# A gated scan ahead of two expert layers: the scan stage with merged halves, a root with scale and bias, and larger transfer pieces

## The diff under test

- ACT: one tanh for both halves of r (1024 columns, written where the decay goes) and one for both halves of i; the exponentials stay separate, as their scale differs by half; one square for both halves.
- The root takes a scale of -0.25 and a bias of 0.25 and reads the squares directly; the DVE pass that subtracted 1 and bounded the result is gone, and the bound is now a maximum inside the DVE multiplication that makes the scan's input.
- PE: the transposes go r, i, x, both halves each, and wait for r, i and x separately; the banks of a pair are neighbours. They write PSUM with a step of n columns, as a load now puts n neighbouring rows (4 KB for n = 4) in one partition.
- POOL: one store for a chunk with 1 KB pieces instead of two with 512 B pieces; the row buffer holds both halves side by side.
- The small constant loads are issued by ACT instead of SyncE (SP), five of them instead of four.
- The last chunk (7 tiles) has a root, an input, scans, row matmuls and copies for each of its two loads, with groups in another order.

The core of the diff, with blank lines, most of the unchanged lines and the declarations of semaphores left out:

```diff
 GATE_C = 8.0
+LEAST_NORM = 0.5e-3
 BIG = 3.0e38
...
         th_i = parts["th"].rearrange("p (b c) -> p b c", b=2)
-        th_r = [xrow[:, :, :].rearrange("p s d -> p (s d)")[:, 0:LW], yout[:, :, :].rearrange("p s d -> p (s d)")]
         rowbuf = w2room[:, 0:CHUNK * HB * RW].rearrange("p (t h c) -> p t h c", h=HB, c=RW)
+        row_logits = [rowbuf[:, :, 0, 0:E], rowbuf[:, :, 1, P:RW]]
+        stored_rows = w2room[:, 0:CHUNK * HB * RW].rearrange("p (t c) -> p t c", c=HB * RW)[:, :, E:E + D]
...
+        LAST_TILES = tiles_of[-1]
+        LAST_GROUPS = [((0, 0), (0, 1), (0, 2)), ((1, 0), (1, 1), (1, 2)), ((0, 3), (0, 4), (0, 5)),
+                       ((1, 3), (1, 4), (1, 5)), ((0, 6), (1, 6))]
+        assert LAST_TILES == 7 and LOAD == 4
         def units_before(s):
...
         def _(sp):
-            sp.dma_start(ap_sb[:, 0, :], a_param.rearrange("(h p) -> p h", p=P),
-                         allow_slow_non_contiguous=True).then_inc(consts_dma, 16)
-            sp.dma_start(turn_gate[:, :, P:P + E], moe_w_gate.rearrange("(h p) e -> p h e", p=P)
-                         ).then_inc(consts_dma, 16)
-            sp.dma_start(emb[:, :], moe2_expert_emb).then_inc(consts_dma, 16)
-            sp.dma_start(tau[:, 0:1], moe2_tau.partition_broadcast(P)).then_inc(consts_dma, 16)
             def load_rows(s, par, tiles):
...
                         sp.wait_ge(x_T, units_before(s) - 2 * HB + HB * (j + 1))
-                    for k, a in enumerate((r_f, i_f, x_f)):
+                    for k, (a, loaded) in enumerate(((r_f, r_loaded), (i_f, i_loaded), (x_f, x_loaded))):
                         sp.dma_start(rows_in[:, j, k, 0:n, :],
-                                     a[ds(s * CW + j * LW, n * P), :].rearrange("(t p) d -> p t d", p=P)
-                                     ).then_inc(rows_loaded[j], 16)
+                                     a[ds(s * CW + j * LW, n * P), :].rearrange("(p t) d -> p t d", p=P)
+                                     ).then_inc(loaded[j], 16)
...
                         sp.wait_ge(logits_made, NS)
-                        for hf in range(HB):
-                            sp.wait_ge(rows_stored[hf], 16 * NS)
+                        sp.wait_ge(rows_stored, 16 * NS)
                     elif i > 1:
...
             def store_rows(s, tiles):
-                for hf in range(HB):
-                    pool.wait_ge(row_copied, GROUPS * s + GROUPS // HB * (hf + 1) + 2)
-                    pool.dma_start(h_rows[ds(s * CW, tiles * P), hf * P:(hf + 1) * P].rearrange(
-                        "(t p) c -> p t c", p=P), rowbuf[:, 0:tiles, hf, 0:P]).then_inc(rows_stored[hf], 16)
+                if isinstance(s, int) and s == NS - 1:
+                    pool.wait_ge(row_copied, GROUPS * s + len(LAST_GROUPS) + 2)
+                else:
+                    pool.wait_ge(row_copied, GROUPS * (s + 1) + 2)
+                pool.dma_start(h_rows[ds(s * CW, tiles * P), :].rearrange("(t p) c -> p t c", p=P),
+                               stored_rows[:, 0:tiles, :]).then_inc(rows_stored, 16)
...
-            for hf in range(HB):
-                pool.wait_ge(rows_stored[hf], 16 * NS)
+            pool.wait_ge(rows_stored, 16 * NS)
...
         def _(act):
-            act.wait_ge(consts_dma, 64)
+            act.dma_start(ap_sb[:, 0, :], a_param.rearrange("(h p) -> p h", p=P),
+                          allow_slow_non_contiguous=True).then_inc(consts_dma, 16)
+            act.dma_start(turn_gate[:, 0, 0:E], moe_w_gate[0:P, :]).then_inc(consts_dma, 16)
+            act.dma_start(turn_gate[:, 1, P:P + E], moe_w_gate[P:D, :]).then_inc(consts_dma, 16)
+            act.dma_start(emb[:, :], moe2_expert_emb).then_inc(consts_dma, 16)
+            act.dma_start(tau[:, 0:1], moe2_tau.partition_broadcast(P)).then_inc(consts_dma, 16)
+            act.wait_ge(consts_dma, 80)
...
+            banks = ps.rearrange("p (b c) -> p b c", c=512)
             def half(s, par, j, n):
                 c0, w = j * LW, n * P
-                u = lambda hf: units_before(s) + j * HB + hf
+                u = units_before(s) + j * HB
+                decay = a_sb[:, par, :, c0:c0 + w]
+                act.wait_ge(r_T, u + HB)
+                act.activation(decay, banks[:, 0:2, 0:w], ACT.Tanh, scale=0.5).then_inc(r_free, HB)
+                act.wait_ge(i_T, u + HB)
+                act.wait_ge(x_free, u + HB)
+                act.activation(th_i[:, :, 0:w], banks[:, 2:4, 0:w], ACT.Tanh, scale=0.5).then_inc(i_free, HB)
+                act.wait_ge(r_free, u + 2 * HB)
                 for hf in range(HB):
-                    act.wait_ge(r_T, u(hf) + 1)
-                    act.activation(th_r[hf][:, 0:w], bank(3 * hf)[:, 0:w], ACT.Tanh, scale=0.5).then_inc(r_free, 1)
-                    act.wait_ge(i_T, u(hf) + 1)
-                    act.wait_ge(x_free, u(hf) + 1)
-                    act.activation(th_i[:, hf, 0:w], bank(3 * hf + 1)[:, 0:w], ACT.Tanh, scale=0.5
-                                   ).then_inc(i_free, 1)
-                    act.wait_ge(r_free, u(hf) + 3)
-                    act.activation(a_sb[:, par, hf, c0:c0 + w], th_r[hf][:, 0:w], ACT.Exp,
+                    act.activation(decay[:, hf, :], decay[:, hf, :], ACT.Exp,
                                    bias=ap_sb[:, 4, hf:hf + 1], scale=ap_sb[:, 4, hf:hf + 1]).then_inc(decay_done, 1)
-                for hf in range(HB):
-                    act.wait_ge(decay_done, u(hf) + 1)
-                    act.activation(q_sb[:, par, hf, c0:c0 + w], a_sb[:, par, hf, c0:c0 + w], ACT.Square
-                                   ).then_inc(square_done, 1)
+                act.wait_ge(decay_done, u + HB)
+                act.activation(q_sb[:, par, :, c0:c0 + w], decay, ACT.Square).then_inc(square_done, 1)
+            def root(par, c0, w, squares):
+                act.wait_ge(square_done, squares)
+                act.activation(q_sb[:, par, :, c0:c0 + w], q_sb[:, par, :, c0:c0 + w], ACT.Sqrt,
+                               bias=quarter[:, 0:1], scale=-0.25).then_inc(n_done, 1)
...
                     half(s, par, j, n)
-                w = tiles * P
-                act.wait_ge(q_done, 2 * (s + 1))
-                act.activation(q_sb[:, par, :, 0:w], q_sb[:, par, :, 0:w], ACT.Sqrt, scale=-0.25
-                               ).then_inc(n_done, 1)
+                if isinstance(s, int) and s == NS - 1:
+                    for j, n in loads(tiles):
+                        root(par, j * LW, n * P, CHUNK // LOAD * s + j + 1)
+                else:
+                    root(par, 0, CW, CHUNK // LOAD * (s + 1))
...
-            def turn_inputs(s, j, n, hf):
-                if hf == 0:
-                    k = 1 if isinstance(s, int) and s == 0 else s + 1
-                    pe.wait_ge(rows_loaded[j], 48 * k)
-                u = units_before(s) + j * HB + hf
-                for a, (free, done) in enumerate(((r_free, r_T), (i_free, i_T), (x_free, x_T))):
-                    pe.wait_ge(free, u + 1)
-                    for t in range(n):
-                        mm = pe.transpose(bank(3 * hf + a)[:, t * P:(t + 1) * P],
-                                          rows_in[:, j, a, t, hf * P:(hf + 1) * P], ident[:, :])
-                    mm.then_inc(done, 1)
+            def turn_inputs(s, j, n):
+                k = 1 if isinstance(s, int) and s == 0 else s + 1
+                u = units_before(s) + j * HB
+                for a, (loaded, free, done) in enumerate(((r_loaded, r_free, r_T), (i_loaded, i_free, i_T),
+                                                          (x_loaded, x_free, x_T))):
+                    pe.wait_ge(loaded[j], 16 * k)
+                    for hf in range(HB):
+                        pe.wait_ge(free, u + hf + 1)
+                        turned = bank(2 * a + hf)[:, 0:n * P].rearrange("c (p t) -> c t p", t=n)
+                        for t in range(n):
+                            mm = pe.transpose(turned[:, t, :], rows_in[:, j, a, t, hf * P:(hf + 1) * P], ident[:, :])
+                        mm.then_inc(done, 1)
...
                 for j, n in loads(tiles):
-                    for hf in range(HB):
-                        turn_inputs(s, j, n, hf)
+                    turn_inputs(s, j, n)
                 if not (isinstance(s, int) and s == 0):
...
             chunks(pe, stage)
-            rows_and_logits(NS - 1, tiles_of[-1], 0, GROUPS)
+            for g, tiles in enumerate(LAST_GROUPS):
+                hf_last, t_last = tiles[-1]
+                pe.wait_ge(row_copied, GROUPS * (NS - 1) + g + 1)
+                pe.wait_ge(scan_done, 2 * NS + t_last // LOAD * HB + hf_last + 1)
+                for k, (hf, t) in enumerate(tiles):
+                    mm = pe.matmul(bank(6 + g % 2)[:, k * RW:(k + 1) * RW], h_sb[:, hf, t * P:(t + 1) * P],
+                                   turn_gate[:, hf, :], start=True, stop=True)
+                mm.then_inc(row_T, 1)
...
             dve.memset(L[:, :, :], 0.0)
+            dve.memset(quarter[:, :], 0.25)
```

(81 more changed lines are left out.)

## The computation

```python
def scan_layer(x, r_gate, i_gate, a_param):          # x, r_gate, i_gate: (2, 5056, 256) float32
    a_base = 1 / (1 + exp(-a_param))
    log_a = 8.0 * sigmoid(r_gate) * log(clip(a_base, 1e-6, 1 - 1e-6))
    a_t = exp(log_a)
    norm = sqrt(maximum(1 - a_t * a_t, 1e-6))
    x_gated = norm * sigmoid(i_gate) * x
    h = 0                                            # one state per sequence and channel
    for t in range(S):
        h = a_t[:, t] * h + x_gated[:, t]
        y[:, t] = h
    return y

def reference(...):
    rows = scan_layer(...).reshape(10112, 256)
    rows = moe1(rows)   # logits = rows @ w_gate; each token to one of 8 experts, 1264 tokens each,
                        # by descending logit; then relu(rows @ w1[e]) @ w2[e], F = 1024
    return moe2(rows)   # expert by the largest cosine with expert_emb / tau, no capacity, same widths
```

## Where the time went without the edit

| | before |
|---|---|
| time, median of 3 runs | 1358.64 us (1358.34 to 1363.31) |
| profiled execution | 1362.19 us, span 1360.7 us |
| PE, DVE, ACT, POOL busy, share of the span | 92%, 59%, 54%, 28% |
| mean granted TensorE clock | 0.942 |

### Profiler output for the unedited kernel

The page is one execution under the profiler, slowest core; times in us unless marked ns, Lnnn a source line. Parts: engine busy times, 40 slices in busy tenths (PEclk is TensorE's granted clock), DMA queues, the critical chain, the costliest instruction groups (busy, mean ns, idle before and its releaser), DMA issues.

```text
span 1360.7 us, 28183 instructions
## 1 busy us (share of the span) xinstructions
PE 1251.6 (92%) x9337; PEld 1172.4 (86%) x9339; DVE 806.6 (59%) x2130; ACT 738.8 (54%) x1364; POOL 383.2 (28%) x531
## 2 busy tenths in 40 slices
PE   4777688976999999999999998899999999999997
PEld 4766567853999999999999997899999999999996
DVE  6889877777566566656666667444355434335332
ACT  7988636651566576757676675343344434334332
POOL 0111100001544444444444432122222222222222
PEclk9898866669999999999999999899999999999999
DMA  7888522201222222222232211722133313111111
GB/s 234 266 283 265 176 90 69 88 32 50 66 90 71 79 71 75 75 75 75 71 108 78 75 43 49 208 61 93 46 96 105 93 61 107 43 46 38 45 40 46
DMA packets 81197, 128.58 MB, mean 94 GB/s; under 512 B 7910, under 2 KB 64111, under 8 KB 81104
## 3 DMA queue, kind: packets, MB, share of 16 engines
q1 hardware_dynamic: 62448, 74.10, 17.5%
q0 software_dynamic: 18384, 53.02, 12.3%
q10 hardware_dynamic: 272, 0.26, 0.1%
HBM read 94.09 MB, written 35.10 MB: 95 GB/s over the span
## 4 chain that ended last, share of the span: by engine, by line
PE 79%; DVE 8%; issue 3%; DMA 2%; ACT 1%; SPq 0%; POOL 0%; DVEq 0%; POOLq 0%; ACTq 0%
PE ps L1018 12%; PE ps L1022 11%; PE ps L1019 11%; PE ps L1057 11%; PE ps L1041 6%; PE ps L1043 6%; PE ps L1042 6%; PE ps L1056 5%; PE ps L1004 3%; PE ps L911 3%; DVE arena L1349 2%; PE ps L898 2%; PE ps L852 1%; PE ps L844 1%; PE ps L835 1%
## 5 line engine op out<-in xcount | busy, mean ns | idle before, releaser
L1018 PE MATMUL ps<-xTh,w1h 128*128 128x256 f32 x1312 | 376.3, 287 | 4.9 <-issue 3.4
L1022 PE MATMUL ps<-xTl,w1h 128*128 128x256 f32 x1312 | 372.9, 284 | 0.2 <-DVE xTl L1569 0.2
L1019 PE MATMUL ps<-xTh,w1l 128*128 128x256 f32 x1312 | 372.7, 284 | 0.0
L1684 DVE SCALAR_TENSOR_TENSOR hidl<-ps,hidh 128x512 fp32r<-128x512 f32 x328 | 225.7, 691 | 227.4 <-ACT hidh L711 226.1
L711 ACT ACTIVATE hidh<-ps 128x512 fp32r<-128x512 f32 x328 | 195.0, 596 | 246.2 <-PE ps L1022 246.2
L1018 PEld LDWEIGHTS ps<-xTh,w1h 128*128 128x128 f32 x1312 | 252.4, 192 | 5.9 <-issue 3.8
L1019 PEld LDWEIGHTS ps<-xTh,w1l 128*128 128x128 f32 x1312 | 252.7, 193 | 1.7
L1022 PEld LDWEIGHTS ps<-xTl,w1h 128*128 128x128 f32 x1312 | 252.9, 193 | 0.6 <-DVE xTl L1569 0.6
L1057 PE MATMUL ps<-w2hl,hidh 128*128 128x512 f32 x672 | 239.0, 399 | 1.4 <-DVE hidl L1684 1.4
L1041 PE MATMUL ps<-w2hl,hidh 128*128 128x264 f32 x640 | 185.1, 289 | 0.0
L1043 PE MATMUL ps<-w2hl,hidl 128*128 128x264 f32 x640 | 182.1, 284 | 0.0
(11 more groups left out here) (309 smaller groups left out, 2049.8 us busy)
## 6 DMA issues: line engine op xcount, KB each, us to landing
w1st<-in_moe_w_dram SPq DMA_DIRECT2D x20, 1024.0 KB, 5.2
w2room<-in_moe_w_dram SPq DMA_DIRECT2D x19, 1024.0 KB, 5.8
xrow<-y_rows POOLq DMA_DIRECT2D x43, 258.0 KB, 3.1
arena<-in_r_gate_dram SPq DMA_DIRECT2D x19, 512.0 KB, 4.5
arena<-in_i_gate_dram SPq DMA_DIRECT2D x19, 512.0 KB, 5.5
arena<-in_x_dram SPq DMA_DIRECT2D x19, 512.0 KB, 6.3
h_rows<-w2room POOLq DMA_DIRECT2D x18, 512.0 KB, 4.2
y_rows<-arena SPq DMA_DIRECT2D x7, 258.0 KB, 7.0
```

The costliest lines, as they stand in the source:

```text
L1018: pe.matmul(o, wh, xTh[:, hf, :], start=(hf == 0), stop=False)
L1019: pe.matmul(o, wl, xTh[:, hf, :], start=False, stop=False)
L1022: mm = pe.matmul(o, wh, xTl[:, hf, :], start=False, stop=(hf == HB - 1))
L1684: dve.scalar_tensor_tensor(out=hidl[:, 2 * fp:2 * fp + 2, :].rearrange("p c t -> p (c t)"), in0=bank(fp), scalar=0.0, in1=hidh[:, 2 * fp:2 ...
```

## Forecast, written ahead of the run

No engine alone was taken as the scan stage's limit: ACT and DVE, with hand-overs through PE, set the period. 1358.6 - 7 (chunks) - 3 (start) - 1.5 (end) gave about 1347 us, range 1338 to 1356.

## Timing with the edit

New time over old: 0.9972, so close to no change.

| | before | after |
|---|---|---|
| median | 1358.93 us (22 runs) | 1355.38 us (22 runs) |
| ratio of medians, 95% interval | | 0.9972 [0.9963, 0.9982] |
| span of the profiled execution | 1360.7 us | 1353.0 us |
| mean granted TensorE clock in it | 0.942 | 0.944 |

What follows compares the result with a forecast made beforehand.

Steps and rivals of the forecast that it cites:

- The period of a chunk: Scan stage: ACT and DVE each get about 1 us shorter, so 0.8 us off 15.4 us, 7 us over nine periods.
- The merging of ACT's calls: ACT in each chunk: six merged calls for twelve save about 0.16 us each, 0.9 us.
- The start: Before the first scan input: loads issued 1.9 us earlier and a start upon r alone bring 3 us.
- if the constants don't come late behind the big loads: Start of the kernel: the condition set on the 3 us gain there; no size or chance given.
- The end: Last scan input to last logits, 11.1 us: split in two parts, with copies under the scans, it loses about 1.5 us.
- the DMA isn't the limit in the steady chunks: Scan stage loads: the DMA keeps up, PE hardly waits after the start; larger pieces relieve what isn't the limit.
- the step in PSUM: PE's transposes: a much higher cost of writing with a step was named only as the strongest way to be wrong.
- the strongest rival: PE's stepped transposes cost much more and hold up ACT 1 us or more per chunk: about 1368 us; slower had chance 0.06.
- routing and the expert layers: Stages behind the scan: untouched by the change, they should only move forward; no term in the sum.

## Review

### Why the gain was a third of the forecast

The main cause of the measured gain is the removal of the two DVE passes over the squares, and the main cause of its smallness is that the small constants were moved beside the big row loads. In the kernel of before, the root with scale and bias alone gave 1350.7 us (ratio 0.9927). With the constants put back ahead of the rows, the changed kernel took 1349.7 us (0.9933) instead of 1355.4 us (0.9972). The two versions are equal within their intervals. All else in the change together is worth nothing that the times show.

The forecast was about 12 us: 7 from nine chunks, 3 from the start, 1.5 from the end. In the profiled executions the chunks gave 11.0 us, the start cost 4.0 us and the end 1.8 us; the scan stage ended 5.1 us earlier, and the medians differ by 3.6 us. With the constants ahead of the rows and the last chunk in one part the kernel took 10.7 us less than before on its chip (0.9917). That is near the forecast, but by luck: nearly all of it comes from the chunks.

**The period of a chunk: right for DVE, the size too small.** The forecast took ACT and DVE together for the limit, each about 1 us shorter, and took 0.8 us off a period of 15.4 us, 7 us in all. The profile shows 14.1 us, 1.2 us less, 11 us in all. DVE's busy time fell by 1.1 us a chunk, and all of it came out of the period, as DVE's chain of input, scans, gates and copies sets it. With the passes put back in the merged kernel the period was 16.5 us and the time 1376 us; a part of this is PE's clock, 0.80 in those chunks.

**The merging of ACT's calls: counted, and worth nothing.** The forecast took 0.9 us a chunk off ACT, from recorded durations. A call of 1024 columns takes 1.02 us, as estimated, but consecutive calls overlap by about 0.1 us in the trace, and ACT's busy time differs by only 0.3 us a chunk between merged and separate calls. With the calls taken apart again the kernel took 1354.4 us (0.9963), no longer than merged, and its steady chunks 14.0 to 14.2 us, as merged. ACT has slack in the loop for these 0.3 us; whether it had it for 0.9 us wasn't tested.

**The start: the step that failed.** The forecast gave 3 us for row loads that are issued 1.9 us earlier, "if the constants don't come late behind the big loads". They did: ACT, which waits for all of them before it starts, waited until 11.42 us instead of 5.62 us. DVE's table of small constants, which follows, ended at 20.1 us instead of 14.3 us, and DVE's first gated input stood behind it. So the first scan input came at 29.01 us instead of 25.01 us. A term of -3 us was +4. That the traffic is the cause was shown in two ways: with the constants ahead of the rows on SyncE the first scan input came at 23.5 us and the kernel took 5.7 us less; with the constants still issued by ACT but the rows held back until they had landed, it came at 25.3 us and the kernel took 3.2 us less, though its row loads were issued 4.6 us later. The prediction had named the condition and given it no price.

**Part of that delay goes with the piece size.** With 1 KB pieces ACT's wait ended at 9.86 us, with 4 KB pieces at 11.42 us. The Trainium skill, DMA: Bandwidth & Descriptors, Queues, rings and completion order, says that each DMA engine takes turns packet by packet between the queues that have work; the trace agrees in direction, but the wait fell by 1.56 us only, while the pieces were a quarter as large.

**The end: wrong in sign in the trace, not visible in the time.** Split in two parts, the last chunk was to lose 1.5 us. It gained 1.8 us, 13.1 instead of 11.3: the first copies waited 1.57 us for the single store of the chunk before, and the second part of the scan stood behind them on DVE. In one part again it took 11.9 us, but the kernel's 1354.9 us doesn't differ from 1355.4 us by more than the noise.

**What wasn't priced at all: PE's clock.** Two chunks with the same work took 14.20 us at a granted clock of 1.00 and 15.34 us at 0.89; the last 20 row matmuls, which DVE's copies wait for, took 2.93 us in one and 4.24 us in the other. A chunk got longer only where the low clock fell on these: with ACT's calls apart four chunks at a mean of 0.88 took no longer than 14.22 us. In the last stretch the clock was 0.62. With 6 extra products in each chunk and 24 ahead of the last one, in a kernel otherwise alike, the clock rose from 0.92 to 0.96 and from 0.70 to 1.00, and the kernel took 1345.7 us instead of 1353.4 us. With the six products alone in the changed kernel the median moved by 0.4 us, though its profile shows no long chunk; why it gained so little stays open.

**Right as forecast:** the DMA isn't the limit in the steady chunks (a period of 13.98 us with 1 KB pieces, 14.14 us with 4 KB); the step in PSUM costs PE nothing (290 ns for a transpose, 294 ns in the same kernel without the step, 302 ns in that of before), so the strongest rival, that PE would hold ACT up by 1 us a chunk, didn't come; routing and the expert layers only moved forward. From the end of the scan stage to the end of the span 1183.6 us pass after, 1186.2 and 1184.0 us in two profiles of before.

**What stays open.** In the profile the scan stage ends 5.1 us earlier, while the medians differ by 3.6 us. Single profiles vary by 2 us or more, so the gap isn't explained further.

### What to carry to other kernels

Small loads that an engine needs before its first operation belong ahead of the bulk loads; here it cost 5.7 us to issue them beside 3 MB of rows, although the rows came earlier. Where engines hand work round in a loop, an operation counts only on the engine whose chain sets the period: 1.4 us of passes a chunk on DVE were worth 8 to 10 us in the kernel, 0.3 us a chunk on ACT nothing. Price a merge of calls by the distance of their starts, since recorded durations overlap. Where PE waits in such a loop and then stands in it, look at the granted clock of each stretch: cheap products in the waits brought 7.7 us in one version, and 0.4 us, which is nothing, in another.

### What the runs showed of the hardware

- Loads of under 20 KB in all landed 4.6 us after the first was issued when alone (5.7 us), and 10.3 us after it beside 3 MB of row loads (11.4 us).
- The last 20 row matmuls of a chunk took 2.93 us at the full clock, 4.24 us in a chunk with a mean clock of 0.89 and 5.27 us in one with 0.80. DVE's wait ahead of a copy behind them was 0.28 us at the full clock and 0.78 us in the other two.
- The length of PE's wait alone doesn't tell the clock behind it. In the changed kernel a wait of 1.88 us went with 1.00 or 0.89, and with the passes back 2.70 us went with 0.80. But in the kernel of before a wait of 2.96 us was followed by 16 transposes in 1.96 us (chunk at 1.00), and one of 2.97 us by the same 16 in 3.67 us (chunk at 0.79). That idle time of PE lowers the clock is supported by the runs with extra products; the wait was not varied by itself.
- A tanh of 512 columns on ScalarE is recorded with 0.60 us, and the next call starts 0.48 to 0.49 us after it; for 1024 columns it is 1.02 and 0.92 us. Two recorded durations overlap by about 0.1 us.
- The root of 2048 columns took 2.00 us with a bias read from memory and 1.91 us without.
